# Four reorderings in a kernel of attention and two MLPs: block sums, an inverse root, a query's transpose, a total

**Profiler page.** One profiled execution on the slowest core, in us unless ns is written; L12 is line 12 of the kernel. 1 busy time (PEld: TensorE's weight loads), 2 busy tenths in 40 slices (PEclk: granted clock), 3 DMA queues, 4 the chain that ended last, 5 costly groups with the idle time before them and its releaser, 6 DMA issues.

```text
span 618.0 us, 10870 instructions
## 1 busy us (share of the span) xinstructions
PE 608.2 (98%) x3990; PEld 568.4 (92%) x3990; DVE 422.2 (68%) x844; ACT 322.7 (52%) x621; POOL 171.2 (28%) x223
## 2 busy tenths in 40 slices
PE   8989999999999999999999999999999999999997
PEld 7779899999999998889988899999999988988886
DVE  4887866665633669877776789998544586666643
ACT  5785554534434436655555577676333375555542
POOL 4774411211110322222220745560200222222200
PEclk9999999999999999999999999999999999999999
DMA  9999821342211302222221432224123032222102
GB/s 261 186 247 209 190 60 35 95 95 46 75 54 52 93 18 85 69 69 68 69 69 34 135 106 69 71 66 134 38 76 94 3 100 69 68 69 69 34 2 103
DMA packets 96188, 53.92 MB, mean 87 GB/s; under 512 B 33736, under 2 KB 90312, under 8 KB 95944
## 3 DMA queue, kind: packets, MB, share of 16 engines
q1 hardware_dynamic: 95704, 52.44, 32.3%
q10 hardware_dynamic: 432, 0.79, 0.3%
HBM read 50.07 MB, written 3.15 MB: 86 GB/s over the span
## 4 chain that ended last, share of the span: by engine, by line
PE 88%; DMA 3%; POOL 3%; SPq 2%; DVE 2%; ACT 1%; issue 1%; DVEq 0%; POOLq 0%
PE bank L943 11%; PE bank L945 11%; PE bank L947 11%; PE bank L885 10%; PE bank L886 10%; PE bank L887 10%; PE bank L1052 7%; PE bank L1051 7%; PE bank L1050 7%; DMA blk<-in_v_dram 2%; POOL blk L646 2%; PE bank L869 1%; PE bank L817 1%; PE bank L847 1%; ACT kT L1230 1%
## 5 line engine op out<-in xcount | busy, mean ns | idle before, releaser
L1737 DVE TENSOR_TENSOR h_lo<-pd,h_hi 128x384 fp32r<-128x384 f32 x112 | 70.5, 631 | 28.1 <-ACT h_hi L1457 13.9
L1052 PE MATMUL bank<-y_hi,h_lo 128*128 128x512 f32 x192 | 76.1, 396 | 0.0
L1051 PE MATMUL bank<-y_lo,h_hi 128*128 128x512 f32 x192 | 75.8, 395 | 0.0
L1050 PE MATMUL bank<-y_hi,h_hi 128*128 128x512 f32 x192 | 74.8, 390 | 0.0
L706 POOL TENSOR_TENSOR ws_raw<-x_raw 128x256 f32<-128x256 f32 x16 | 12.2, 759 | 208.2 <-PE bank L947 127.5
L885 PE MATMUL bank<-h_hi,z_hi 128*128 128x384 f32 x192 | 64.5, 336 | 0.0
L886 PE MATMUL bank<-h_lo,z_hi 128*128 128x384 f32 x192 | 64.2, 334 | 0.0
L887 PE MATMUL bank<-h_hi,z_lo 128*128 128x384 f32 x192 | 64.2, 334 | 0.0
L1311 ACT CAST h_hi<-pd 128x384 fp32r<-128x384 f32 x48 | 24.7, 514 | 49.4 <-DVE pd L1767 37.5
L1441 ACT COPY part<-bank 128x384 f32<-128x384 f32 x48 | 23.0, 478 | 43.8 <-PE bank L947 42.7
L1952 DVE TENSOR_TENSOR total<-part,bank 128x384 f32<-128x384 f32 x48 | 26.3, 552 | 24.8 <-ACT part L1441 18.1
(11 more groups left out here) (216 smaller groups left out, 1706.4 us busy)
## 6 DMA issues: line engine op xcount, KB each, us to landing
x_raw<-in_moe_w_in_dram SPq DMA_DIRECT2D x32, 256.0 KB, 3.3
y_raw<-in_moe_w_out_dram SPq DMA_DIRECT2D x32, 256.0 KB, 2.8
x_raw<-in_moe_w_gate_dram SPq DMA_DIRECT2D x24, 256.0 KB, 3.5
y_raw<-in_moe_w_val_dram SPq DMA_DIRECT2D x24, 256.0 KB, 3.4
z_raw<-in_moe_w_out_dram SPq DMA_DIRECT2D x16, 384.0 KB, 3.5
k_rows<-in_k_dram SPq DMA_DIRECT2D x8, 384.0 KB, 5.9
qn<-in_q_dram SPq DMA_DIRECT2D x12, 256.0 KB, 6.7
vw_early<-in_v_dram SPq DMA_DIRECT2D x12, 192.0 KB, 5.5
```

What stands on the lines that cost most here:

```text
L1050: nc.tensor.matmul(AB[t][:], a_hi, w_hi, start=begins, stop=False, skip_group_check=True)
L1051: nc.tensor.matmul(AB[t][:], a_hi, w_lo, start=False, stop=False, skip_group_check=True)
L1052: last = nc.tensor.matmul(AB[t][:], a_lo, w_hi, start=False, stop=ends, skip_group_check=True)
L1737: nc.vector.tensor_tensor(dst, full, high.bitcast(f32), ALU.subtract).then_inc(done, 1)
```

**Starting point.**

| what | before |
|---|---|
| median of 3 runs | 619.4 us (619.28 to 620.45) |
| profiled execution, its own time | 620.07 us |
| its span in the trace | 618.0 us |
| TensorE matmuls busy | 608.2 us (98%) |
| TensorE weight loads busy | 568.4 us (92%) |
| VectorE busy | 422.2 us (68%) |
| ScalarE busy | 322.7 us (52%) |
| GpSimd busy | 171.2 us (28%) |
| TensorE busy from 62 to 70 us | 6.89 of 8.00 us |
| TensorE busy from 240 to 250 us | 9.88 of 10.00 us |
| TensorE's granted clock | 1.00 throughout |

**Task.**

```python
def _attn_ref(q, k, v):            # q, k, v: (2, 8, 768, 64)
    block, window = (32, 16)
    k_sum = k.reshape(B, H, nb, block, D).max(axis=3)
    v_sum = v.reshape(B, H, nb, block, D).mean(axis=3)
    scores_l = scale * np.matmul(q, k.transpose(0, 1, 3, 2))
    mask_l = np.abs(pos[:, None] - pos[None, :]) < window
    scores_s = scale * np.einsum('bhsd,bhnd->bhsn', q, k_sum) + np.log(block)
    scores_all = np.concatenate([np.where(mask_l, scores_l, -1e9), scores_s], axis=-1)
    a = softmax(scores_all)
    return np.matmul(a, np.concatenate([v, v_sum], axis=2))

def _moe_ref(x, w_gate, w_val, w_out, rms_g):      # x: (1536, 512), d_ff 1536
    rms = np.sqrt(np.mean(x * x, axis=-1, keepdims=True) + 1e-06)
    xn = x / rms * rms_g
    g = xn @ w_gate
    silu = g * (1.0 / (1.0 + np.exp(-g)))
    return silu * (xn @ w_val) @ w_out

def _moe2_ref(x, w_in, w_out):                     # d_ff 2048
    h = x @ w_in
    return (h - np.tanh(h)) @ w_out
```

**Patch.** Four moves, none of which changes an operation or a wait. Batch 1's block sums are gathered behind the first gate product and value product of the next step, not ahead of them, and ScalarE writes the averages one step later. GpSimd does tile 2's inverse root behind both halves of tile 4's centring. TensorE transposes query 1 behind the first scores. In the second pair of the second MLP of batch 0, VectorE adds a total ahead of two sums of x^T.

```diff
--- before.py
+++ after.py
@@ -661,10 +661,8 @@
             spread_maxima(0)
             for T in range(TPB):
                 centre(T, 0)
-                if T == TPB - 2:
-                    inverse_rms(T - 2)
                 centre(T, 1)
-                if T >= 2 and T != TPB - 2:
+                if T >= 2:
                     inverse_rms(T - 2)
                 if T + 2 < TPB:
                     move_windows(T + 2)
@@ -1122,8 +1120,8 @@
                 keep_clock_up((7, 0, 5, 3)[c])
                 transpose_k(c)
             transpose_q(0)
+            scores_in_place()
             transpose_q(1)
-            scores_in_place()
             keep_clock_up(9)
             scores(1)
             transpose_probs(0, 0)
@@ -1170,7 +1168,6 @@
             gate(0, 1, 1)
             transpose_q1(3)
             val(0, 1, 1)
-            gather_sums()
 
             for i in range(1, J1 // 2):
                 T = TPB + i - 1
@@ -1179,6 +1176,7 @@
                 if i == 1:
                     transpose_q1(4)
                     val(0, j, 0)
+                    gather_sums()
                     scores(T)
                     gate(0, j, 1)
                     transpose_q1(5)
@@ -1551,10 +1549,6 @@
             split_y(2)
             tanh_half(0, 1, 1)
             high_h(0, 1, 1)
-            act.wait_ge(means_mm, 2)
-            for slot in range(2):
-                means(vw_late[:, slot], bank[6]).then_inc(means_act, 1)
-
             for i in range(1, J1 // 2):
                 T = TPB + i - 1
                 j = 2 * i
@@ -1563,6 +1557,9 @@
                 tanh_half(0, j, 0)
                 if T == TPB:
                     high_h(0, j, 0)
+                    act.wait_ge(means_mm, 2)
+                    for slot in range(2):
+                        means(vw_late[:, slot], bank[6]).then_inc(means_act, 1)
                     exp(T, 0)
                     tanh_half(0, j, 1)
                     exp(T, 1)
@@ -2004,9 +2001,11 @@
                 low_tile(p, "C11")
                 if i + 1 < NP:
                     split_sums(p + 1)
-                if g + 1 < G:
+                if g + 1 < G and i > 1:
                     x_sums(i)
                 add_total(p, "C22", "P5", 3 * p + 3, part[:, 2, :], VB)
+                if g + 1 < G and i == 1:
+                    x_sums(i)
                 diff_tile(p, "C22")
                 diff_tile(p, "C21")
                 low_tile(p, "C22")
```

**Forecast.** The prediction took TensorE, busy for 98% of the span, to bound the kernel. Its terms summed as 619.4 - 0.5 (gather) - 0.15 (total) = 618.8 us, with query part and inverse root counted as 0; range 617.8 to 619.8.

**Outcome.** New time over old: 1.0042, so close to no change.

| what | before | after |
|---|---|---|
| median of 12 runs of each | 619.48 us (619.22 to 620.45) | 622.47 us (620.18 to 624.61) |
| ratio after to before | | 1.0042, 95% interval 1.003 to 1.0055 |
| span of the profiled execution | 618.0 us | 622.6 us |
| TensorE's mean granted clock, profiled execution | 1.00 | 0.994 |

The change makes the kernel slower by 0.42%. The forecast was 618.8 us, with a change within 0.2% as the likeliest outcome; it was wrong. The 12 runs of the changed kernel spread with the granted clock: 5 have a mean clock of 0.994 and a median of 623.8 us, 4 have 0.997 and 622.1 us, 3 have 0.999 or 1.00 and 620.2 to 621.4 us. The profiled execution is the one of 624.6 us.

What follows compares the result with a forecast made beforehand.

Steps and rivals of the forecast that it cites:

- The new wait of 0.5 us for the copy of query 3: At query 4's transpose, about 68.4 us: TensorE would wait about 0.5 us for VectorE's copy, which ends at 68.87 us.
- The wait of 1.1 us for the block sums: Ahead of the gather at 67.34 us: TensorE's wait for GpSimd's last sum would go; net 0.5 to 0.6 us off.
- The gap of 0.3 us: Before TensorE's product at 247.16 us, behind the total: a gap of at most 0.3 us, once; 0.15 us off.
- The forecast's slower case: Attention tiles: query 1's later transpose passes its delay down and averages hold up the exponentials, 620.3 us; slower by over 0.2%: chance 0.04.

**Why the prediction was wrong.**

The change made the kernel slower by 0.42% (622.47 against 619.48 us, ratio 1.0042, interval 1.003 to 1.0055). The main cause is TensorE's clock. With query 1's transpose behind the first scores, TensorE stands idle for 1.1 us in one piece at 12 to 13 us, waiting for the copy of query 0. In 9 of 12 runs the mean granted clock over the whole kernel was then 0.997 or less; in the profiled one it was 0.50 for nearly 7 us, and the nine matmuls behind the first scores took 4.04 in place of 2.27 us. That part of the change alone cost 0.55% (622.5 us, interval 0.42 to 0.68%). With that part taken back out of the change, 0.20% was left (620.5 us); with four unread matmuls in the gap and the new order kept, 0.13% (620.4 us), and the clock was 0.999 or 1.00 in all 11 runs of each.

Point by point:

- **The query part, query 1's transpose moved behind the first scores, was counted as 0, at worst 0.3 us. This is the step that failed.** It measured 3.4 us by itself. The forecast saw that TensorE would wait for the copy of query 0, and costed the wait only as time. It didn't ask what idle time does to the clock, though the 9 unread matmuls behind the first scores bear the name keep_clock_up and stand there for nothing else. The order by itself, with the gap filled, was indeed worth about 0.1 us. A pause of about 0.7 us in the old order, with nothing moved, brought the fall as well, in four of six runs: from 619.7 us at a clock of 1.00 to 623.5 us at 0.994. The Trainium skill, "TensorE: Matmul & The Clock Gate", section "What's actually happening", says that TensorE's clock has two rates and that recent activity sets it, and that the same kernel can differ in this from run to run; the traces agree, with 0.50 and 1.00 in the stretches, and with 5, 4 and 3 of 12 runs at a mean of 0.994, 0.997 and above.
- **The inverse root of tile 2, moved behind tile 4's centring, was counted as 0; it cost 0.8 us by the traces.** That VectorE would scale tile 2 later was seen, by 0.3 us, but its next mask pass was said to end as late as before; it began 3.6 us behind tile 5's scores in place of 2.3 us. What was missed is that the scaling would then meet GpSimd's subtraction for the low part of x. The scaling took 1.75 us in place of 0.80 us, and tile 5's mask pass, which comes behind it on VectorE, and the first gate product waited. When GpSimd was made to wait for the scaling, the scaling took 0.75 us again and the kernel was level with before (ratio 1.0001). Before the change the two met too, but VectorE had begun first: then GpSimd's subtraction took 1.73 us in place of 1.28 us, and no product of TensorE waited for it. The Trainium skill, "SBUF — State Buffer", section "Who interferes with whom", says that a VectorE instruction with two inputs in SBUF and a GpSimd instruction that reads SBUF shut each other out, and that the one that begins first runs through. The durations agree, if not to the last tenth: the one that began second took 1.0 and 0.45 us longer than alone, where the first still ran for 1.2 and 0.6 us.
- **The gather of the block sums, moved behind two products, was counted as 0.5 us gained; it lost 0.6 us by the traces.** The new wait of 0.5 us for the copy of query 3 came as forecast. The wait of 1.1 us for the block sums, which it was to replace, was one run's chance: of eight traces with the gather in its old place only that one has it. That the forecast took it as a property of the kernel was a fault of its own. From query 3's transpose to tile 6's scores it was 9.6 us in that trace, 8.5 us in a second one of the same kernel, and 9.1 us with the gather moved. Nor does it help to copy query 3 earlier: the wait then comes for VectorE's next result, 0.59 us.
- **The total, put ahead of two sums of x^T, was counted as 0.15 us gained; it gave 0.5 us by the traces.** The mechanism was right and the size too small. The gap of 0.3 us closed, the next step lost its 0.1 us, and a further step of 0.1 us some 13 us later went with it. Alone the part measured 0.9991 (0.9983 to 1.0000).
- The forecast's slower case gave 620.3 us by another mechanism: query 1's later transpose would hand its delay down the tiles, and the averages would hold up the exponentials. The order hands down 0.1 us, and the averages show no delay (7.78 us from tile 6's scores to the transposes of its probabilities, with the gather moved or not).

The three smaller parts add up to +0.8 + 0.6 - 0.5 = +0.9 us, against 0.20% (1.2 us, interval 0.7 to 1.7) measured without the query part. The query part alone (0.55%) and the rest (0.20%) make more than the whole change's 0.42%: alone, all 5 runs had the low clock, in the whole change 9 of 12 had it in some measure. What decides between the levels of the clock from run to run with the same gap, and why the whole change keeps it more often, stays open. So does how often the block sums really come late.

**What to carry to other kernels.**

Idle time of TensorE can have two prices: its own length, and what the granted clock does after it. Where a kernel carries dummy matmuls, suspect every gap near them, and fill it before you judge a new order. A wait that rests on a load is to be seen in a second trace before a gain is booked on it; and before an operation moves on VectorE or GpSimd, look at what the other one is running at that moment.

**What the runs showed of the hardware.**

- A gap of 1.1 us in TensorE's work, in place of one of 0.75 us, cost 3 us in the profiled run. The clock fell to 0.50 about 1.1 us behind the end of the gap in the changed kernel and 0.2 us behind it in the one with the query part alone (from stretches of 1 us). In both it came back nearly 7 us later, although TensorE was busy all the while.
- VectorE's scaling and GpSimd's subtraction took 0.75 and 1.28 us apart, 1.75 and 1.27 us with GpSimd first, 0.80 and 1.73 us with VectorE first.
- The loads at the start land at varying times with the same program: VectorE's third copy of k began at 7.23 and 8.20 us in the two traces of the kernel before, and between 6.91 and 8.74 us over all kernels. In those two traces tile 1's scores moved with it (16.44 and 17.42 us), so single spans can't be compared below 1 us without subtracting it.
